# A three-stage attention and two-layer kernel on one core: first values gated on keys, softmax of two first groups on VectorE, and probabilities turned by VectorE in halves from the second tile on

## What was changed

At the start SP waits for the keys of group 1 before it issues the values of the first three groups, then issues the first weights, waits for the values of group 1, and issues the other three. Group 1 gets group 0's path (shift on DVE, one exp on ACT, sums on DVE), and the order of the start is changed on ACT and DVE; PE has three products on zeros behind each of the first two scores. Tile 1 (groups 3 to 5) keeps its path and steps, with the old functions renamed (scores_first, values_first, save_first_heads). From tile 2 on, a group is computed so: PE scores with slots laid out so that the row quarter of PSUM is 4 heads of both sets and the bank the rest; DVE maxima; ACT eight exps with row sums straight from PSUM; DVE reciprocals and the multiplication of the probabilities (turn_probs), block transposes of two quarters, and one step later of the other two; PE values, whose bank is now the set; DVE one transpose from PSUM (turn_values), ACT and DVE save x_hi and x_lo. No PE transpose, no copy of it. A first group's scores are made at f = 15 of the tile two before its own, its turn at 16 and 17, its values at f = 4 of the next tile. Scores wait for `turned` in place of x_ready, in all tiles. The inputs are laid out accordingly on the host.

```diff
-SCORES_AT = {3: 0, 7: 1, 11: 2}
-TRANSPOSE_AT = {f + 1: g for f, g in SCORES_AT.items()}
-VALUES_AT = {f + 2: g for f, g in SCORES_AT.items()}
-SAVE_AT = {f + 3: g for f, g in SCORES_AT.items()}
+EARLY_SCORES = {3: 0, 7: 1, 11: 2}
+EARLY_TRANSPOSE = {f + 1: g for f, g in EARLY_SCORES.items()}
+EARLY_VALUES = {f + 2: g for f, g in EARLY_SCORES.items()}
+EARLY_SAVE = {f + 3: g for f, g in EARLY_SCORES.items()}
+EARLY = 2 * GPT
+AHEAD = 15
+SCORES_AT = {AHEAD: 0, 5: 1, 10: 2}
+TURN_AT = {f + 1: g for f, g in SCORES_AT.items()}
+TURN_REST_AT = {f + 2: g for f, g in SCORES_AT.items()}
+VALUES_AT = {4: 0, 9: 1, 14: 2}
+SAVE_AT = {5: 0, 10: 1, 14: 2}
...
     def half_of(st, j):
-        return (j + st) % 2
+        return (st + j // 2) % 2
...
+    def v_of(b, st, j, c):
+        at = Q_W + K_W + (c * SLOTS + j) * DH
+        return grp[b][DH * st:DH * (st + 1), at:at + DH]
...
+    def attention(t, f, at):
+        if f not in at:
+            return None
+        to = t + 2 if f >= AHEAD else t + 1
+        if t == 0 and to == 1 or to >= TILES:
+            return None
+        return GPT * to + at[f], to, at[f]
...
             sp.dma_start(ident[:, :], ident_in).then_inc(ident_loaded, 16)
+            sp.wait_ge(qk_loaded[1], 16 * (Q_W + K_W) // 512)
             for c in range(3):
                 load_first(c, Q_W + K_W, GRP_W, v_loaded)
-            for j in range(RAW):
+            load_raw(0, 0, first=True)
+            sp.wait_ge(v_loaded[1], 16 * V_W // 512)
+            for j in range(1, RAW):
                 load_raw(j, j, first=True)
...
                 if not own_place:
-                    pe.wait_ge(x_ready, g)
+                    pe.wait_ge(turned, g)
...
             def scores(c, at):
+                for cc in range(CPG):
+                    for u in range(2):
+                        for q in range(SLOTS):
+                            st, j = q // 2, 2 * u + q % 2
+                            last = nc.tensor.matmul(
+                                psum[CHUNK * q:CHUNK * (q + 1), at.bank + u, KEYS * cc:KEYS * (cc + 1)],
+                                q_of(ring(c), st, j, cc), k_of(ring(c), st, j, cc), start=True, stop=True)
+                last.then_inc(scores_ready, 1)
...
                 pe.wait_ge(v_loaded[ring(c)], loads(g, c, V_W // 512))
-                pe.wait_ge(probs_t_ready, g + 1)
+                if g < EARLY:
+                    pe.wait_ge(probs_t_ready, g + 1)
+                else:
+                    pe.wait_ge(probs_turned, g - EARLY + 1)
...
             def values(c, at):
+                for cc in range(CPG):
+                    for j in range(SLOTS):
+                        for st in range(SETS):
+                            q0 = (j % 2) * 2 * P + (j // 2 * CPG + cc) * CHUNK
+                            last = nc.tensor.matmul(
+                                at.loop_values_at[CHUNK * j:CHUNK * (j + 1), st, :, cc, :],
+                                at.probs_t[DH * st:DH * (st + 1), q0:q0 + CHUNK],
+                                v_of(ring(c), st, j, cc), start=True, stop=True)
+                last.then_inc(heads_ready, 1)
...
             first_scores(0)
+            keep_warm(3)
             first_scores(1)
+            keep_warm(3)
             first_scores(2)
...
+            def loop_exp(g, at):
+                act.wait_ge(shifted, g + 1)
+                for u in range(2):
+                    for c in range(CPG):
+                        n = CPG * u + c
+                        last = nc.scalar.activation(at.loop_probs[:, n, :], at.scores[:, u, c, :], ACT.Exp,
+                                                    scale=SCALE, bias=at.safe[:, n:n + 1],
+                                                    accum_out=at.loop_sums[:, n:n + 1])
+                last.then_inc(exp_ready, 1)
...
             exp_scores(0, first_att[0])
-            first_exp(1, first_att[1])
+            exp_scores(1, first_att[1])
             save_probs_t(0, first_att[0])
             save_probs_t(1, first_att[1])
             first_exp(2, first_att[2])
-            save_heads(0, 0, 0, first_att[0])
             save_probs_t(2, first_att[2])
-            save_heads(1, 1, 0, first_att[1])
-            save_heads(2, 2, 0, first_att[2])
+            save_first_heads(0, 0, 0, first_att[0])
+            save_first_heads(1, 1, 0, first_att[1])
+            save_first_heads(2, 2, 0, first_att[2])
...
+            def turn_blocks(at, quarters):
+                for q in quarters:
+                    for h in range(2):
+                        to = CHUNK * (q // 2 * 2 + h)
+                        last = nc.vector.transpose(
+                            at.probs_t[to:to + CHUNK, (q % 2) * 2 * P:(q % 2 + 1) * 2 * P].rearrange("p (n k) -> p n k", k=CHUNK),
+                            at.loop_halves[CHUNK * q:CHUNK * (q + 1), :, h, :])
+                return last
+            def turn_probs(g, at):
+                dve.wait_ge(exp_ready, g + 1)
...
+                nc.vector.tensor_tensor(at.loop_probs, at.loop_probs,
+                                        at.loop_inv.unsqueeze(2).broadcast_to([P, SETS * CPG, KEYS]),
+                                        ALU.mult).then_inc(normalised, 1)
+                dve.wait_ge(normalised, g + 1)
+                turn_blocks(at, (0, 1))
+            def turn_probs_rest(at):
+                turn_blocks(at, (2, 3)).then_inc(probs_turned, 1)
+            def turn_values(g, at):
+                dve.wait_ge(heads_ready, g + 1)
+                nc.vector.transpose(at.probs_t.rearrange("p (s n) -> p s n", s=SETS), at.loop_values).then_inc(turned, 1)
...
             shift_scores(0, 0, 0, 0, first_att[0])
-            first_maxima(1, first_att[1])
+            shift_scores(1, 1, 0, 0, first_att[1])
             sum_rows(0, first_att[0])
             first_maxima(2, first_att[2])
-            first_inverses(1, first_att[1])
+            sum_rows(1, first_att[1])
```

More of the change, by code:

```diff
@@ L161, in build @@
     probs_t_ready = S("probs_t_ready")
+    probs_turned = S("probs_turned")
     heads_ready = S("heads_ready")
@@ L242, in build, with early @@
                  Att(ATT, first[:, 1024:1536], leaky_flat[:, 0:512], stats[:, 2, :, :])]
+    def attention(t, f, at):
[5 more added lines that the diff above has]
+        return GPT * to + at[f], to, at[f]
+    def early(t, f, at):
+        return GPT + at[f] if t == 0 and f in at else None
     def ring(c):
@@ L560, in tile_a @@
                             pe.wait_ge(x_ready, GPT * t + 2 * GPT)
-                    g0, c0 = GPT * t + GPT, GPT * (tp + 1)
+                    first, turn = early(t, f, EARLY_SCORES), early(t, f, EARLY_VALUES)
+                    ahead, due = attention(t, f, SCORES_AT), attention(t, f, VALUES_AT)
                     def wait_for_next():
-                        if not last_tile and f in SCORES_AT:
-                            wait_scores(g0 + SCORES_AT[f], c0 + SCORES_AT[f])
-                        if not last_tile and f in VALUES_AT:
-                            wait_values(g0 + VALUES_AT[f], c0 + VALUES_AT[f])
-                    gemm1(n0 + f, f % NF, (tp + f // NF) % 2, last_tile and f >= NF,
-                          wait_for_next)
-                    if not last_tile:
-                        if f in SCORES_AT:
-                            scores(c0 + SCORES_AT[f], loop_att[SCORES_AT[f]])
-                        if f in TRANSPOSE_AT:
-                            transpose_probs(g0 + TRANSPOSE_AT[f], loop_att[TRANSPOSE_AT[f]])
-                        if f in VALUES_AT:
-                            values(c0 + VALUES_AT[f], loop_att[VALUES_AT[f]])
+                        for g in (first, ahead and ahead[0]):
+                            if g is not None:
+                                wait_scores(g, g)
+                        for g in (turn, due and due[0]):
+                            if g is not None:
+                                wait_values(g, g)
+                    gemm1(n0 + f, f % NF, (tp + f // NF) % 2, last_tile and f >= NF, wait_for_next)
+                    if first is not None:
+                        scores_first(first, loop_att[first % GPT])
+                    if early(t, f, EARLY_TRANSPOSE) is not None:
+                        g = early(t, f, EARLY_TRANSPOSE)
+                        transpose_probs(g, loop_att[g % GPT])
+                    if turn is not None:
+                        values_first(turn, loop_att[turn % GPT])
+                    if ahead:
+                        scores(ahead[0], loop_att[ahead[2]])
+                    if due:
+                        values(due[0], loop_att[due[2]])
                     gemm2_a(n0 + f - LAG, f - LAG, t)
@@ L813, in first_maxima, with loop_maxima @@
                 nc.vector.tensor_scalar(at.safe, at.st[:, 0, :], -SCALE, None, ALU.mult).then_inc(shifted, 1)
+            def loop_maxima(g, gi, tp, t, at):
+                dve.wait_ge(scores_ready, g + 1)
+                edge = None
```

(18 more changed lines are left out.)

105 lines of the change are left out of this document (72 added, 33 removed).

## What the kernel has to compute

```python
for c in range(S // 32):                     # chunks of 32 queries
    k_ctx = k[:, :, max(0, 32*c-16):min(S, 32*c+40)]      # and the same of v
    k_full = concat([mem_k, k_ctx])          # 8 memory keys first
    a = softmax(q_c @ k_full.T / 8)          # row maximum subtracted
    out[c] = a @ v_full
x = out.reshape(3072, 512)
x = leaky(x @ w_in, 0.01) @ w_out            # first layer, d_ff = 2048
h = x @ w2_in                                # second layer
g = (a0 + a1*h + a2*h^2 + a3*h^3) / (1 + |b0|*|h| + |b1|*h^2 + 1e-6)
y = g @ w2_out
```

## Where the time went without the edit

| | us |
|---|---|
| median of 3 runs | 1152.62 (1152.61 to 1153.93) |
| the profiled execution, its own time | 1152.93 |
| its span, first to last instruction | 1151.1 |
| PE busy | 1136.9 (99%) |
| DVE busy | 741.6 (64%) |
| ACT busy | 565.9 (49%) |
| POOL busy | 132.6 (12%) |
| mean granted PE clock | 0.997 of full speed |

### Profiler output for the unedited kernel

The page is one execution under the profiler, slowest core; times in us unless marked ns, Lnnn a source line. Parts: engine busy times, 40 slices in busy tenths (PEclk is TensorE's granted clock), DMA queues, the critical chain, the costliest instruction groups (busy, mean ns, idle before and its releaser), DMA issues.

```text
span 1151.1 us, 22841 instructions
## 1 busy us (share of the span) xinstructions
PE 1136.9 (99%) x8950; PEld 1066.0 (93%) x8950; DVE 741.6 (64%) x1385; ACT 565.9 (49%) x1184; POOL 132.6 (12%) x132
## 2 busy tenths in 40 slices
PE   7999999999999999999999999999999999999998
PEld 6999999999999999999999999999999999999996
DVE  5554444444445454443327888888888888888886
ACT  4223223323233332322227676676767667676765
POOL 4991120211202112100000000000000000000000
PEclk8999999999999999999999999999999999999999
DMA  7662434334434255210786010020201002020000
GB/s 265 198 201 102 169 108 156 130 114 157 163 131 154 74 184 175 83 56 2 285 278 241 1 65 18 1 83 1 83 1 71 13 1 83 1 83 1 28 1 28
DMA packets 44311, 114.77 MB, mean 100 GB/s; under 512 B 5040, under 2 KB 5168, under 8 KB 44208
## 3 DMA queue, kind: packets, MB, share of 16 engines
q1 hardware_dynamic: 44208, 113.33, 28.5%
HBM read 77.66 MB, written 35.65 MB: 98 GB/s over the span
## 4 chain that ended last, share of the span: by engine, by line
PE 95%; DVE 2%; ACT 1%; issue 1%; DMA 0%; SPq 0%; DVEq 0%
PE psum L512 15%; PE psum L514 15%; PE psum L513 15%; PE psum L527 8%; PE psum L546 8%; PE psum L547 8%; PE psum L545 8%; PE psum L528 7%; PE psum L529 7%; PE psum L484 2%; PE psum L461 1%; PE psum L469 1%; DVE g_lo L860 1%; DVE scratch L857 0%; ACT g_hi L688 0%
## 5 line engine op out<-in xcount | busy, mean ns | idle before, releaser
L512 PE MATMUL psum<-x_hi,w_hi 128*128 128x384 f32 x1020 | 342.5, 336 | 1.5 <-DVE x_lo L851 1.5
L514 PE MATMUL psum<-x_hi,w_lo 128*128 128x384 f32 x1020 | 342.6, 336 | 0.0
L513 PE MATMUL psum<-x_lo,w_hi 128*128 128x384 f32 x1020 | 341.6, 335 | 0.0
L857 DVE TENSOR_TENSOR scratch<-psum,scratch 128x384 f32<-128x384 f32 x128 | 71.3, 557 | 237.6 <-ACT scratch L682 236.9
L682 ACT ACTIVATE scratch<-psum 128x384 f32<-128x384 f32 x128 | 62.8, 491 | 279.2 <-PE psum L514 275.3
L512 PEld LDWEIGHTS psum<-x_hi,w_hi 128*128 128x128 f32 x1020 | 191.5, 188 | 8.4 <-issue 2.3
L513 PEld LDWEIGHTS psum<-x_lo,w_hi 128*128 128x128 f32 x1020 | 191.5, 188 | 5.4
L514 PEld LDWEIGHTS psum<-x_hi,w_lo 128*128 128x128 f32 x1020 | 191.4, 188 | 0.0
L527 PE MATMUL psum<-g_hi,w_hi 128*128 128x384 f32 x512 | 177.5, 347 | 0.0
L529 PE MATMUL psum<-g_hi,w_lo 128*128 128x384 f32 x512 | 171.3, 335 | 0.0
L528 PE MATMUL psum<-g_lo,w_hi 128*128 128x384 f32 x512 | 171.2, 334 | 0.0
(11 more groups left out here) (75 smaller groups left out, 1407.4 us busy)
## 6 DMA issues: line engine op xcount, KB each, us to landing
raw<-weights_in SPq DMA_DIRECT2D x64, 256.0 KB, 4.1
scratch<-groups_in SPq DMA_DIRECT2D x21, 768.0 KB, 6.1
scratch<-groups_in SPq DMA_DIRECT2D x21, 512.0 KB, 4.4
w_hi_scratch<-w_high SPq DMA_DIRECT2D x32, 256.0 KB, 4.1
w_lo_scratch<-raw SPq DMA_DIRECT2D x32, 256.0 KB, 4.5
w_hi<-w_hi_scratch SPq DMA_DIRECT2D x32, 256.0 KB, 3.6
w_lo<-w_lo_scratch SPq DMA_DIRECT2D x32, 256.0 KB, 4.5
x_hi_scratch<-x_hi SPq DMA_DIRECT2D x8, 768.0 KB, 3.3
```

The lines of the kernel that those rows point to most:

```text
L512: nc.tensor.matmul(bank, hi, x_hi[:, b, k, :], start=(k == 0), stop=False)
L513: nc.tensor.matmul(bank, hi, x_lo[:, b, k, :], start=False, stop=False)
L514: last = nc.tensor.matmul(bank, lo, x_hi[:, b, k, :], start=False, stop=(k == KT - 1))
```

## Measured

Faster: a run takes 0.77% less time than it did.

Measured: 1143.69 us median (1142.51 to 1145.51, four runs) against 1152.61 for the kernel before on the same chip, a ratio of 0.9923 with the interval 0.9905 to 0.994. The forecast was 1140.2 us, range 1136.5 to 1147. So the kernel became faster by 8.9 us where 12.4 were foretold.

What follows compares the result with a forecast made beforehand. TensorE was taken as the bound, busy 1136.9 of 1151.1 us. Transposes 8.3, x_ready waits 2.2, exp wait 0.5 and start 1.4 summed to 12.4 us less, so 1152.62 becomes 1140.2 us, range 1136.5 to 1147.

Steps and rivals of the forecast that it cites:

- Transposes, 8.3 us: First-layer loop: removing the PE transposes of 18 groups shortens a step each by 0.46 us, 8.3 us less.
- Waits for x_ready, 2.2 us: Loop, before scores: three PE stops for x_lo, 1.5 us idle plus 0.7 us restart cost, all go.
- The exp wait, 0.5 us: Loop: the PE wait for an exp at 353.74 us goes with the transposes, 0.5 us; tile 0's stays.
- What was costed at nothing in the loop: Loop: reordered bursts (+-0.05 us each of 36), added VectorE and ScalarE work and moved SP waits cost no time.
- the wait for `turned`: Loop, one step after the values: VectorE's turn should finish with 1.5 us to spare before PE asks.
- VectorE's room at f=16: Loop's worst step: VectorE leaves its turn at 10.6 to 11.9 us, before its next max is due at about 15.6.
- D: Loop bursts: the new order packs badly, up to 28.4 us more, 1168.6 us, or 1154.4 for values alone; 5%.
- E: Loop: transposes are hidden in the product stream or steps keep their length, giving 1149.0 us; 1%.
- C: Loop: a new wait for `turned`, exps or VectorE's halves, 1.1 us in each of six tiles, 1146.8 us; 7%.
- The start, 1.4 us less: Before the first layer's first product: earlier group 2 exps and a possibly held clock gain 0.7 to 2.1 us, middle 1.4.
- B: Start gives nothing or takes back: half clock on first dense products costs 2.4 us, or gated values late; 1144.0 us, 15%.
- The forecast with its own range: Whole kernel: the summed forecast holds, by itself 1138 to 1142.5 us; 72%.

Runs made afterwards that it cites:

- the exchange alone: Kernel before the change, with scores waiting for `turned` instead of x_ready and the probabilities' copy waiting for x_ready: 1150.88 us, ratio 0.9989.
- the leaner starts: Changed kernel without the warm products behind two scores and with group 0 saved early: 1142.20 us; the same with 5 instead of 13 zero products at first: 1141.97 us.
- both kernels with the fill: Changed kernel with 48 small zero products before the first scores, replacing two of 13 large ones: 1146.11 us; the same with group 0 saved early: 1145.70 us.
- the leanest start: Changed kernel without warm products behind two scores, group 0 saved early, and 5 instead of 13 zero products at the start: 1141.97 us, ratio 0.9904.

## Looking back

### Why the prediction came out as it did

**Transposes, 8.3 us: right.** Put back alone they cost 18 steps x 0.46 = 8.3 us, seen as 8.0 us between two loops and 7.6 us between the medians.

**Waits for x_ready, 2.2 us: right mechanism, too large a size.** All three stops went. In the execution that was read they had cost what I said: their steps took 5.72, 5.71 and 6.28 us where a step with a burst takes 5.15, 2.3 us in all. But I took the stops of one execution as if each had them; a second profile of the kernel before has one, which cost 0.5 us, and the exchange alone gave 1.5 us in the loop and 1.1 to 1.5 us in the median. In the two pairs of profiles the loop gained 594.1 - 583.4 = 10.7 and 592.5 - 582.6 = 9.9 us, 10.3 in the mean, where 11.0 were foretold.

**The exp wait, 0.5 us: right in kind.** Its step took 5.11 us in place of 4.61. It belongs to the same scatter (0.16 us of idle at the most outside tile 0 in the second profile); no PE wait for exps is left outside tile 0.

**What was costed at nothing in the loop: right.** The bursts take 0.86 us in the new order, the block transposes 436 ns (0.4 taken, 0.36 to 0.71 as bounds), and the second tile has PE busy for 73.00 of 73.00 us. The 1.5 us left at the wait for `turned` sufficed, as did VectorE's room at f=16. Rivals D and E are out, and C but for small change: three or four steps at tile ends take 4.24 to 4.28 us in place of 4.16, some 0.3 us a run, whose cause stays open. The rule of the Trainium skill (TensorE: Matmul & The Clock Gate, Part 3, The mechanism) that a weight load overlaps running products only when its row group differs, by which scores would get dearer, does not decide the time of these pieces: scores that stay on one half two and four times in a row take the same 0.86 us.

**The start, 1.4 us less: the step that failed.** Four profiles have the old start (24.0, 24.2, 25.2 and 25.0 us to the second gemm1) and three the new one (27.4, 24.9 and 26.1): in the mean 1.6 us more, not 1.4 less. Three parts of it:
- "PE stands 1.15 us inside its first values burst at 14.23 for nothing that the profile names" stood among the rival's evidence, and went unused in the sum. It is a stop at an instruction block. The change traded the first stop for a longer second one inside group 2's transposes (2.21, 1.39 and 1.94 us in its three profiles), at the head of the chain to the first product. The earlier exps for group 2 could not be used. In the profile read, where the first keys landed 1 us later, PE's transposes of group 2 began at 16.25; in the other two they began at 15.15 and 15.40, as forecast (15.1), and the fourth of them ran at 17.09 and 17.89.
- The order of the saves was listed in the change and not priced. Its three subtractions in a row cost 1.11 us in one profile of the changed kernel and 0.3 us in the other; moving them back did not show in the median alone.
- The clock did hold where I hoped, at 2.4 GHz until 20.3 us, and it was worth little, since PE then waited for other things. It was luck, too: with the same products it fell at 15.0 to 17.0 us in three other kernels, and without them it held until 18.7. The rule of the Trainium skill (TensorE: Matmul & The Clock Gate, Part 1), by which the start would have gained 2.1 us, agrees with this trace in that the clock fell behind a stretch with PE busy 1.07 of 4.30 us, and not in what holding it was worth.

Of the rivals, B is what happened, for another reason than its clock: 1144.0 was its time, and 1143.69 was measured. That the two are so close is luck, as B's 2.4 us were priced by a half clock over dense products. The forecast with its own range (1138 to 1142.5) was missed by 1.2 us. By the profiles the miss of 3.5 us is 1.4 + 1.6 = 3.0 us of the start and 0.7 us of the loop; what is left over is less than a few profiles resolve.

What stays open is the start's sign. The old start with the new loop gains 8.8 us, the changed kernel 8.9 and 8.6: the medians show neither the 1.4 us nor a loss, with intervals of some 1.5 us to either side. The loss rests on seven profiles whose starts scatter by up to 2.6 us, the stop's price on the 2.4 us that a badly placed crossing costs. And whether the leaner starts truly beat the changed kernel wants more runs.

### What to carry to other kernels

Price a step's removal by the step's length with and without it, not by its instructions' durations: it was right here, 0.46 us forecast and found in each of 18 steps. Take waits only after a second profile, as sub-microsecond stops scatter between executions. And where a start is full of queued transfers, count PE's instructions: an unexplained "issue" stop inside a burst may be an instruction block that came late, which the end of its packet on the instruction queue tells, and work added ahead of it, even idle-time products, moves it.

### What the runs showed of the hardware

- In the start, PE stood still for no named cause only at fixed counts of its own instructions (222 or 223, 349 or 350, once 477 product records), for 0.2 to 3.2 us, in twelve of fourteen profiles, and went on 1.2 to 1.5 us after the packet of the instruction queue had moved. I had not expected the program's length ahead of a place to decide its time. Single stops of 0.9 to 1.1 us in the loop end in the same way: after 2354 records in both kernels with the fill, whose PE programs are the same (at 192.96 and 191.75 us, packets moved at 191.76 and 190.53), and after 1477 in the leanest start (116.53, packet 115.25).
- A VectorE transpose of 32 partitions x 256 takes 436 ns against 709 to 712 ns for 128x512. Other VectorE rows with 128 partitions, where POOL is idle, take 0.69 us for 512 columns (L960) and 0.56 for 384 (L1008); their line gives, as an estimate, 0.42 us for 256. So a quarter of the partitions seems to save nothing, and the columns count, with some 0.15 us on top. No run varies one of the two alone.
- The order of 64x32 products over the array's eight pieces made no difference to 0.01 us: 0.79 us from burst to next product in all 42 bursts of the kernel before and all 42 of the changed one from 25 us on, in four orders.
